# Two sums of squares as identity matmuls in a linear-attention kernel

## What was changed

The two sums re² + im² (`m2` of a, `n2` of the cumulative product) leave VectorE. ScalarE still writes the squares to SBUF; TensorE then multiplies each half of the real and of the imaginary squares (288 columns) by the identity and adds the two in PSUM, in banks 4 and 5 for `m2` and 6 and 7 for `n2`. ScalarE's Ln and VectorE's multiplications read the sums from PSUM. The floor of 1e-30 moves from VectorE's `max` into the bias of the Ln. TensorE's order becomes: the sum for `n2`, the sum for `m2` of two pieces on, then the transposes.

```diff
@@ -39,7 +39,7 @@
 CAP = 0.4995
 
 
-def attention(nc, q, k, v, a_re, a_im, x_dram, decayed, mem, parts, psum, sem):
+def attention(nc, q, k, v, a_re, a_im, x_dram, decayed, mem, parts, wide_psum, psum, sem):
 
 
 
@@ -64,7 +64,11 @@
     ks = mem("k_scaled", 2 * PIECE * D2).rearrange("p (a l c d) -> p a l c d", a=2, l=PIECE, c=2)
     temps = mem("elementwise", 10 * W)
     squared = temps[:, 0:2 * W].rearrange("p (c w) -> p c w", c=2)
-    sqr, sqi, m2, r0, r2, e, u, n2, w0, z = (temps[:, i * W:(i + 1) * W] for i in range(10))
+    r0, r2, e, u, w0, z = (temps[:, i * W:(i + 1) * W] for i in range(2, 8))
+
+    HW = W // 2
+    m2, n2 = (wide_psum[:, n:n + 2, 0:HW] for n in (4, 6))
+    r0h, r2h, eh, uh, w0h, zh = (t.rearrange("p (b w) -> p b w", b=2) for t in (r0, r2, e, u, w0, z))
     csq = mem("cumulative_squares", PIECE * D2)
     product = mem("step_product", 2 * D2).rearrange("p (m c d) -> p m c d", m=2, c=2)
     QT = mem("q_transposed", NH * S)[:D2].rearrange("p (h c l) -> p h c l", h=NH, c=NC)
@@ -84,6 +88,7 @@
     KB = mem("k_by_time", NH * D2)[:CHUNK].rearrange("p (u h d) -> p u h d", u=NQ, h=QUAD)
     xo = mem("x_out", NH * D)[:CHUNK].rearrange("p (b n) -> p b n", b=BG)
     epsilon = mem("epsilon", 1)
+    floor = mem("floor", 1)
     ones = mem("ones_column", 1)
     least = mem("least_norm", GROUPS)
     under = mem("under_smallest", 1)
@@ -140,7 +145,7 @@
 
     DVE_STEPS = NP * (6 + 2 * PIECE - 1) + 2 * (NC - 1)
 
-    MAG2_SLOT, NORM_SLOT, SCALE_SLOTS, NORMALISE_SLOTS = 0, 4, (6, 8, 10, 12, 14), (15, 17, 19, 21)
+    SCALE_SLOTS, NORMALISE_SLOTS = (6, 8, 10, 12, 14), (15, 17, 19, 21)
     NORMALISE, SCALE = len(NORMALISE_SLOTS), len(SCALE_SLOTS)
     assert max(SCALE_SLOTS + NORMALISE_SLOTS) < 2 * PIECE - 1
     TR = 2 * NB * NP + 1
@@ -154,6 +159,7 @@
             nc.gpsimd.memset(swap_f, 0.0)
             nc.gpsimd.memset(causal, 1.0)
             nc.gpsimd.memset(epsilon, 1e-6)
+            nc.gpsimd.memset(floor, 1e-30)
             nc.gpsimd.memset(ones, 1.0).then_inc(s_pool, 1)
             pool.wait_ge(s_pool, 1)
             nc.gpsimd.affine_select(out=ident, in_=ident, compare_op=ALU.not_equal, fill=1.0, base=0,
@@ -225,7 +231,7 @@
                     act.wait_ge(s_m2, g * NP + s + 1 + START)
 
                     act.wait_ge(s_scale, g * NP + s + START)
-                    nc.scalar.activation(e, m2, ACT.Ln).then_inc(s_act, 1)
+                    nc.scalar.activation(eh, m2, ACT.Ln, bias=floor).then_inc(s_act, 1)
                     act.wait_ge(s_act, steps(1))
                     nc.scalar.activation(r0, e, ACT.Exp, scale=-0.5).then_inc(s_act, 1)
                     nc.scalar.activation(e, e, ACT.Exp, scale=0.5).then_inc(s_act, 1)
@@ -247,7 +253,7 @@
                 def norm_recip(s):
                     act.wait_ge(s_norm, g * NP + s + 1 + START)
                     act.wait_ge(s_kq, g * NP + s + START)
-                    nc.scalar.activation(w0, n2, ACT.Ln).then_inc(s_act, 1)
+                    nc.scalar.activation(w0h, n2, ACT.Ln, bias=floor).then_inc(s_act, 1)
                     act.wait_ge(s_act, steps(1))
                     nc.scalar.activation(w0, w0, ACT.Exp, scale=-1.0).then_inc(s_nrec, 1)
 
@@ -304,21 +310,17 @@
 
         @block.vector
         def _(dve):
-            for n in (s_cum, s_kq, s_m2, s_scale, s_norm, s_mask):
+            for n in (s_cum, s_kq, s_scale, s_mask):
                 dve.sem_inc(n, START)
             with dve.Fori(0, GROUPS) as g:
                 steps = counter(g * DVE_STEPS)
 
-                def mag2(s):
-                    dve.wait_ge(s_asq, g * NP + s + 1)
-                    nc.vector.scalar_tensor_tensor(m2, sqr, 1e-30, sqi, ALU.max, ALU.add).then_inc(s_m2, 1)
-
                 def normalise(s, n):
 
 
                     if n == 0:
                         dve.wait_ge(s_rs, g * NP + s + 1)
-                        nc.vector.tensor_tensor(u, m2, r2, ALU.mult).then_inc(s_dve, 1)
+                        nc.vector.tensor_tensor(uh, m2, r2h, ALU.mult).then_inc(s_dve, 1)
                     elif n < 3:
 
                         dve.wait_ge(s_dve, made["u"])
@@ -334,13 +336,6 @@
                         nc.vector.tensor_tensor(A[:, :, s % AB], A[:, :, s % AB], u.unsqueeze(1).broadcast_to([P, 2, W]),
                                                 ALU.mult).then_inc(s_dve, 1)
                     made["u"] = steps(1)
-
-                def norm(s):
-                    dve.wait_ge(s_csq, g * NP + s + 1)
-                    q2 = csq.rearrange("p (l c d) -> p l c d", c=2, d=D)
-
-                    nc.vector.scalar_tensor_tensor(n2.rearrange("p (l d) -> p l d", d=D), q2[:, :, 0], 1e-30, q2[:, :, 1],
-                                                   ALU.max, ALU.add).then_inc(s_norm, 1)
 
                 def scale_kq(s, n):
 
@@ -357,7 +352,7 @@
                         return
                     if n == 1:
                         dve.wait_ge(s_nrec, g * NP + s + 1)
-                        nc.vector.tensor_tensor(z, n2, w0, ALU.mult).then_inc(s_dve, 1)
+                        nc.vector.tensor_tensor(zh, n2, w0h, ALU.mult).then_inc(s_dve, 1)
                     elif n == 2:
                         dve.wait_ge(s_dve, made["z"])
                         nc.vector.scalar_tensor_tensor(z, z, -2.0, w0, ALU.add, ALU.mult).then_inc(s_dve, 1)
@@ -373,10 +368,6 @@
                 def beside(s, slot):
 
 
-                    if slot == MAG2_SLOT and s + 1 < NP:
-                        mag2(s + 1)
-                    if slot == NORM_SLOT and s >= 1:
-                        norm(s - 1)
                     if slot in SCALE_SLOTS and s >= 1:
                         scale_kq(s - 1, SCALE_SLOTS.index(slot))
                     if slot in NORMALISE_SLOTS and s + 1 < NP:
@@ -416,17 +407,15 @@
 
 
                 made = {}
-                mag2(0)
                 for n in range(NORMALISE):
                     normalise(0, n)
                 for s in range(NP):
                     cumulate(s)
-                norm(NP - 1)
                 for n in range(SCALE):
                     scale_kq(NP - 1, n)
 
                 dve.wait_ge(s_norm, g * NP + NP + START)
-                nc.vector.tensor_reduce(least[:, bass.ds(g, 1)], n2[:, (PIECE - 1) * D:], AX_X, ALU.min).then_inc(s_dve, 1)
+                nc.vector.tensor_reduce(least[:, bass.ds(g, 1)], n2[:, 1, HW - D:], AX_X, ALU.min).then_inc(s_dve, 1)
                 steps(1)
 
                 dve.wait_ge(s_y, g * 2 * NC + START)
@@ -480,10 +469,36 @@
         @block.tensor
         def _(pe):
             pe.sem_inc(s_tr, START)
+            pe.sem_inc(s_m2, START)
+            pe.sem_inc(s_norm, START)
             pe.sem_inc(s_y, START)
             pe.wait_ge(s_const, 3)
             with pe.Fori(0, GROUPS) as g:
-                for s in range(NP):
+                def sum_squares(out, parts_of, done):
+                    for half in range(2):
+                        for c in range(2):
+                            ins = nc.tensor.matmul(out[:, half], ident, parts_of(c, half), start=c == 0, stop=c == 1)
+                    ins.then_inc(done, 1)
+
+                def mag2(s):
+                    pe.wait_ge(s_asq, g * NP + s + 1)
+                    if s:
+                        pe.wait_ge(s_scale, g * NP + s + START)
+                    else:
+                        pe.wait_ge(s_yc, g * 2 * NC + START)
+                    sum_squares(m2, lambda c, half: squared[:, c, half * HW:(half + 1) * HW], s_m2)
+
+                def norm(s):
+                    pe.wait_ge(s_csq, g * NP + s + 1)
+                    if s:
+                        pe.wait_ge(s_kq, g * NP + s + START)
+                    q2 = csq.rearrange("p (b l c d) -> p b l c d", b=2, c=2, d=D)
+                    sum_squares(n2, lambda c, half: q2[:, half, :, c], s_norm)
+
+                mag2(0)
+                mag2(1)
+
+                def turn(s):
                     pe.wait_ge(s_kq, g * NP + s + 1 + START)
                     for j in range(2 * NB):
                         n = 2 * NB * s + j
@@ -498,6 +513,14 @@
                             ins = nc.tensor.transpose(psT[n % 4][:D2, i * P:(i + 1) * P],
                                                       tile[:, (j % NB) * TPB + i].rearrange("p c d -> p (c d)"), ident)
                         ins.then_inc(s_tr, 1)
+
+                for s in range(1, NP + 2):
+                    if s <= NP:
+                        norm(s - 1)
+                    if 2 <= s + 1 < NP:
+                        mag2(s + 1)
+                    if s >= 2:
+                        turn(s - 2)
                 n = 2 * NB * NP
                 pe.wait_ge(s_ends, g + 1)
                 pe.wait_ge(s_ev, g * n + n - 3)
@@ -1416,7 +1439,8 @@
 
     sorted_y_dram = nc.dram_tensor("sorted_y", ((NS + 1) * TILE, DM), F32, kind="Internal").ap()
     with ExitStack() as ctx:
-        psum = [ctx.enter_context(nc.psum_tensor(f"bank{n}", [P, 512], F32))[:, :] for n in range(8)]
```

(4 more changed lines are left out.)

## The computation

```python
def _attn_ref(q, k, v, a_re, a_im):          # B, H, S, D = 4, 8, 768, 48
    mag = np.sqrt(a_re * a_re + a_im * a_im)
    scale = np.minimum(mag, 0.999) / (mag + 1e-06)
    a_re_n, a_im_n = (a_re * scale, a_im * scale)
    for t in range(S):
        ar, ai = (a_re_n[:, :, t, :, None], a_im_n[:, :, t, :, None])
        new_re = ar * S_re - ai * S_im
        new_im = ar * S_im + ai * S_re
        kv = np.einsum('bhd,bhe->bhde', k[:, :, t], v[:, :, t])
        S_re, S_im = (new_re + kv, new_im)
        y[:, :, t] = np.einsum('bhd,bhde->bhe', q[:, :, t], S_re)
    return y
```

## Where the time went without the edit

| | |
|---|---|
| median of 3 runs | 1203.02 us (1201.1 to 1206.52) |
| the profiled execution | 1203.06 us, span 1201.5 us |
| mean granted TensorE clock | 0.882 of full speed |
| busy over the span: PE, DVE, ACT | 903.8, 580.8, 405.0 us |
| in 78.2 to 95.1 us, one piece of 16.9 us: DVE, ACT, PE busy | 16.38, 11.02, 5.36 us |

### Profiler output for the unedited kernel

The page is one execution under the profiler, slowest core; times in us unless marked ns, Lnnn a source line. Parts: engine busy times, 40 slices in busy tenths (PEclk is TensorE's granted clock), DMA queues, the critical chain, the costliest instruction groups (busy, mean ns, idle before and its releaser), DMA issues. The chain is left out here.

```text
span 1201.5 us, 16961 instructions
## 1 busy us (share of the span) xinstructions
PE 903.8 (75%) x5689; PEld 764.2 (64%) x5690; DVE 580.8 (48%) x1317; ACT 405.0 (34%) x721; POOL 75.0 (6%) x111
## 2 busy tenths in 40 slices
PE   0222499951223699965789999759999999999998
PEld 0222399951223599932667777548888888888887
DVE  6999935539999645505122121233333343333333
ACT  4566532334765423221012111213222323233222
POOL 1000000000000000000110010150101010000000
PEclk9766599985566799977799999969999999999999
DMA  4121211211221012164575544150110102000000
GB/s 112 66 79 60 79 41 48 53 43 40 79 79 40 1 41 53 39 209 169 198 275 172 206 145 131 39 156 2 35 44 27 53 13 67 1 27 1 27 1 27
DMA packets 45165, 89.47 MB, mean 74 GB/s; under 512 B 4288, under 2 KB 28096, under 8 KB 44704
## 3 DMA queue, kind: packets, MB, share of 16 engines
q1 hardware_dynamic: 35232, 67.66, 16.3%
q0 software_dynamic: 4224, 12.98, 4.2%
q10 hardware_dynamic: 5632, 7.87, 2.1%
HBM read 72.76 MB, written 15.73 MB: 74 GB/s over the span
## 5 line engine op out<-in xcount | busy, mean ns | idle before, releaser
L498 PE MATMUL bank<-attention 128*96 128x128 f32 x384 | 84.7, 415 | 225.2 <-ACT attention L261 136.8
L498 PEld LDWEIGHTS bank<-attention 128*96 128x96 f32 x384 | 73.4, 197 | 235.8 <-ACT attention L261 146.4
L1371 PE MATMUL bank<-dense_xT,w_in_split 128*128 128x512 f32 x864 | 214.5, 393 | 1.4 <-DVE dense_xT L1281 1.4
L1382 PE MATMUL bank<-dense_hT,w_out_split 128*128 128x512 f32 x864 | 211.6, 389 | 0.0
L1300 DVE TENSOR_TENSOR leaky<-low,bank 128x512 f32<-128x512 f32 x96 | 66.0, 688 | 248.1 <-ACT low L1335 248.1
L1371 PEld LDWEIGHTS bank<-dense_xT,w_in_split 128*128 128x128 f32 x864 | 162.1, 189 | 35.2 <-DVE dense_xT L1281 1.8
L1382 PEld LDWEIGHTS bank<-dense_hT,w_out_split 128*128 128x128 f32 x864 | 162.0, 188 | 34.5 <-DVE dense_hT L1303 0.8
L1335 ACT ACTIVATE low<-bank 128x512 f32<-128x512 f32 x96 | 57.4, 598 | 276.1 <-PE bank L1371 276.1
L549 PE MATMUL bank<-attention 96*96 96x96 f32 x512 | 85.9, 249 | 0.2
L551 PE MATMUL bank<-attention 96*96 96x96 f32 x512 | 85.2, 248 | 0.0
L1181 DVE TENSOR_SCALAR expert_hT<-bank 128x128 f32<-128x128 f32 x64 | 18.6, 291 | 118.5 <-PE bank L1123 118.2
(11 more groups left out here) (173 smaller groups left out, 1228.8 us busy)
## 6 DMA issues: line engine op xcount, KB each, us to landing
w_even<-in_moe_w SPq DMA_DIRECT2D x8, 1536.0 KB, 10.1
w_odd<-in_moe_w SPq DMA_DIRECT2D x8, 1536.0 KB, 9.3
attention<-in_a_re SPq DMA_DIRECT2D x16, 288.0 KB, 2.9
attention<-in_a_im SPq DMA_DIRECT2D x16, 288.0 KB, 3.2
attention<-in_v POOLq DMA_DIRECT2D x16, 288.0 KB, 4.8
attention<-in_k SPq DMA_DIRECT2D x16, 288.0 KB, 3.6
attention<-in_q SPq DMA_DIRECT2D x16, 288.0 KB, 3.9
x_rows<-attention ACTq DMA_DIRECT2D x16, 288.0 KB, 2.6
```

Of the source, the lines that this page charges most:

```text
L498: ins = nc.tensor.transpose(psT[n % 4][:D2, i * P:(i + 1) * P], tile[:, (j % NB) * TPB + i].rearrange("p c d -> p (c d)"), ident)
L1371: ins = nc.tensor.matmul(psH[g % 3], W_in[:, a, k, f * P:(f + 1) * P], xT[:, n % 2, b, k], start=(k == 0 and (a, b) == SPLIT[0]), stop=(k ...
L1382: ins = nc.tensor.matmul(psO[m], W_out[:, a, f, m * P:(m + 1) * P], hT[:, g % HR, b], start=(f == 0 and (a, b) == SPLIT[0]), stop=(f == KF ...
```

## On the chip

The kernel now needs 2.9% more time.

The kernel takes 1237.45 us (median of 4 runs, 1236.42 to 1240.93) against 1203.4 us before: a ratio of 1.0286, 95% interval 1.026 to 1.0313, so 34 us slower. The prediction had said slower, 1222 us, with a range of 1190 to 1240.

The account below looks back on a forecast made before the run. VectorE was taken to set the pace in the attention's first phase. Middle pieces at 17 us, starts and ends at about 3 us a group, and early pieces perhaps at full clock gave about +20 us: 1222 us, range 1190 to 1240.

Parts of the forecast that it names:

- The direction and the mechanism: Attention's first phase: slower, chance 0.67; VectorE waits for z on a longer chain, 1.0 us more than it gained.
- the groups' starts and ends: Where nothing hides the matmuls, at both groups' starts and ends: about 3 us a group more after their own savings.
- Each removed sum: In gaps of VectorE's cumulative product: each sum taken away is worth 0.54 us, 1.1 us a piece.
- A matmul was estimated at 1 us and four at 4 us: On TensorE between square and functions: four matmuls of 288 columns, 1 us each, 4 us in all.
- Waits of 2.1 us for z and 0.4 for the roots of a: VectorE in twelve middle pieces: 2.1 us for z, 0.4 allowed for roots; 12 x 1.4 = 17 us lost.
- early pieces at the full clock: First phase: early pieces perhaps at the full TensorE clock, bringing the sum to about +20 us.
- The way to the other side: Added matmuls bring TensorE to clock 1.0, four take 2 us, some 14 us gained: 1189 us; chance of faster 0.20.

## Review

### Why the time went up, and where the prediction was right and wrong

The main cause is the time of n2's four f32 matmuls. They stand between ScalarE's square of a piece's product and z, VectorE's first use of the reciprocal made from their sum, in the middle of the next piece. They ran at a granted clock of 0.50 (1.2 GHz) and took 4.2 us, for which VectorE had no slack, where its own sum had cost it 0.54 us of the piece. VectorE's waits for z grew from 0.4 us in two places to 41.7 us in sixteen. With n2's sum alone on TensorE the kernel took 1226.9 us, 22.6 of the 34. With the operands rounded so that each matmul is a single pass, the four took 1.33 us at the same clock, z waited only at the two groups' ends (2.48 us each), and the kernel took 1188.3 us, faster than the 1204.3 of before. With matmuls added that nobody reads, which held the clock at 1.00 in the middle pieces from a group's third sum on, the four took 2.1 us (half of 4.15 for both sums) and the time was 1216.4 us. So it is the matmuls' duration, set by passes and clock, and not the hop, the PSUM reads or the queue order that turned a gain into a loss.

The direction and the mechanism were forecast. The size was not: the measured time lies 15 us above the 1222 us and under 3 us inside the range's upper end, and the term that was mis-sized is that of the groups' starts and ends, at 3 us a group where 10.3 us were measured.

- Each removed sum was taken to be worth 0.54 us and not its full 0.75: right. In one dependent chain an operation in a gap hides part of the chain's latency, and this shows again when it is gone: a step of 0.76 us without one took 1.30 with one. With the matmuls out of the way (one pass) the middle pieces fell from 16.94 to 15.83 us, 1.1 for two sums, and with only m2's sum moved by 0.53 us.
- A matmul was estimated at 1 us and four at 4 us, from transposes at the granted clock of 0.50 and two records a matmul: right. Four took 4.20 us. The Trainium skill, TensorE: Matmul & The Clock Gate, section "What's actually happening", says that TensorE is throttled by default and that activity releases it. The trace agrees: after idling 4.9 us the sums started at 0.50 and were at 1.00 from about 76.5 us, after n2's had ended at 74.7, and with added matmuls ahead (the window of 69 to 73 us) they ran at 1.00 throughout. The Trainium skill, FP8 and Floating Point Precision, "TensorE Precision Notes", has full fp32 in four passes. The profile shows it as two records a matmul, and 4.20 us for 4 x 288 columns is 3.6 ns a column, 4.4 cycles of 1.2 GHz; rounded operands left one record and 1.33 us.
- Waits of 2.1 us for z and 0.4 for the roots of a, with 1.4 us lost in each middle piece: right in the sum. From the first to the seventh square of the first group it went from 101.6 to 110.3 us, 1.45 for each of the six pieces. z waited 2.2 us on average there. The roots held VectorE in three of the pieces, 0.2 us a piece on average, half of what was allowed. Pieces differ with the point at which the clock rises: in the shortest, of 17.7 us, it rose to 1.00 some 3 us after the sums began (at about 110.6 us), in the longest, of 19.0, some 6 us after (at about 76.5).
- The starts and ends of the two groups were put at about 3 us a group: this is the term that was mis-sized. In the first group the start (up to the first piece's square) cost 5.3 us, the last piece 1.5 and the tail (from the last square to the second phase) 3.5, together 10.3. At the start two sums lie open, one after the other. The first took 4.20 us where VectorE's add took 0.76. The second had its squares at 16.4 us, but it waits for VectorE's third operation on the first roots, which ended at 17.7, so that its own roots came late and VectorE waited 2.2 us there again. With only m2's sum on TensorE the same start cost 5.2 us; with only n2's it cost 0.2. At the end n2's last sum lies open, and z waited 5.35 us where it had waited 0.20. With the sums in one pass the start cost 0.1 us and the tail 0.7.
- Some 3 us were taken off for early pieces at the full clock (17 and 6 us were summed to 20): nothing came of it. The first two pieces took 18.5 and 18.0 us, and in the first of them the granted clock was 0.50 until n2's sum had ended.
- The sum then closes: 8.7 for the middle pieces and 10.3 for the ends, less 2.1 that the second phase gives back, is 16.9 a group, 34 in all; the second group's middle pieces, last piece and tail lost 8.4, 1.5 and 3.5. From its opening memset to its first mask the second phase takes 4.9 us (169.34 to 174.28) where it took 7.1 (150.28 to 157.34): the granted clock over that stretch was 1.00 and had been 0.66, and the last 24 transposes took 2.8 us where they had taken 5.2.
- The way to the other side was that the added matmuls bring the clock to 1.0, the four take 2 us, z hardly waits and the kernel takes 1189 us. In the change the clock came too late: in five of the first group's six middle pieces ScalarE still got n2's sum 4.0 to 4.3 us after its matmuls began. With the clock held at 1.00 the mechanism is right and its price wrong: z waited 0.34 us and later pieces took 16.26, but 1216.4 us were left, since that kernel's starts still ran at half speed, the first two pieces of each group took 18 to 19 us, and the tails were still 1.5 and 2.9 us longer. What did reach 1188 us was fewer passes, not a faster clock.

### What to carry to other kernels

An operation on a full engine is worth what its removal shortens the chain, not its busy time; and its replacement is priced by its latency on the chain that passes through it, at the clock that its engine will have there. A gain on one engine is lost where that engine then waits for a longer chain: m2's sum gained 0.53 us a piece by itself, and beside n2's it became a longer wait. An engine that is idle most of the time looks free, but here its idleness left it at a granted clock of 0.50: read the granted clock of the stretch before pricing a matmul, and count the passes of its type. Price the starts and ends of a loop one dependency at a time: here, each hand-over was paid in full there.

### What the runs showed of the hardware

At the kernel's start the profile reads a clock of 1.00 while the first sum took 4.20 us, as long as at 0.50; at 1.00 later on, a sum took 2.1. A window of the changed kernel:

```profile
0.00:10.50 10.50, 4.12 (x8) 2.51 (x9) 0.02 (x1) 2.46 (x3) 4.42 (x20) 1.00 0.77 234
```

(Stretch, us, busy time and count of TensorE's matmuls, its weight loads, VectorE, ScalarE and GpSimd, then the granted clock, DMA share, GB/s.) So there the column can't be trusted, and the duration has to decide. Rounded matmuls took 1.33 us for four at the clock of 0.50, more than the 1 us that had been expected; their weight loads took 0.33 us each (median), which is as long as a matmul's share of the 1.33. Reading the sums from PSUM cost VectorE next to nothing: z took 0.758 us from PSUM in the change and 0.750 from SBUF before (medians).
